# Packing the folded blocks of x into full partitions for row-tiled matmuls, and moving the last two groups of y to v directly

### What does this kernel compute?

```python
batch, seq, dim = (2, 3008, 256); d_ff = 2048
X = np.fft.rfft(x, axis=1); Xr, Xi = X.real, X.imag
Yr = Xr @ w_r - Xi @ w_i + b_r
Yi = Xr @ w_i + Xi @ w_r + b_i
Yr, Yi = (np.sign(Y) * np.maximum(np.abs(Y) - 0.01, 0.0) for Y in (Yr, Yi))
y = np.fft.irfft(Yr + 1j * Yi, n=3008, axis=1).reshape(6016, 256)
h = y @ w_in;  y = (h * np.cos(h)) @ w_out
h = y @ w_in2; y = (h * np.clip(h + 3.0, 0.0, 6.0) / 6.0) @ w_out2
```

### What was edited?

Four blocks of x make a quad, held in three tiles of 128 partitions: rows 0 to 63 of blocks 0 and 1, rows 0 to 63 of blocks 2 and 3, and the other rows (padded to 32) of all four. The folds run over 128 partitions, 12 tiles instead of 16 blocks, and six folded tiles are kept instead of four. `dft1` multiplies 64 or 32 rows at a time, each at its own row of the array (`tile_position`), into one PSUM bank for each block, and adds up the two parts of a block there; the moving operand has 95 or 93 columns. A group is now one batch of one quad, and the copies to `u` have another order of addresses. ScalarE copies its half of the last group after the first splits. Groups 10 and 11 of `y` aren't written to `y_spill`: one transfer for each frequency goes from 32 partitions of `y` to one partition of `v`, and the wait for `v_in[1]` stands ahead of `up1(0)` and `up1(1)`.

```diff
 ROWS = 2 * N2
 DC = DIM // P
 BC = BATCH * DC
-XBLOCKS = N2
-NG = XBLOCKS // 2
-FOLDS = 4
-HALVED = 2
+NG = N2 // 2
+NQ, XTILES = N2 // 4, 3 * N2 // 4
+FOLDS = 6
+HALVED = 3
+TOP = P // 2
+C1W = 96
 IDLE_PASSES = 10
 TAIL_PASSES = 8
 TOKENS = BATCH * SEQ
...
         v = r.place("v", [P, BATCH, ROWS, DIM], fp32)
         assert r.at <= w1_at
         early = Region(v_at)
-        xb = [early.place(f"xb{i}", [P, BATCH, 2, DIM], fp32) for i in range(XBLOCKS)]
+        xb = [early.place(f"xb{i}", [P, BATCH, 2, DIM], fp32) for i in range(XTILES)]
+        even = [early.place(f"even{i}", [P, BATCH * DIM], fp32) for i in range(2)]
+        odd = [early.place(f"odd{i}", [P, BATCH * DIM], fp32) for i in range(2)]
         assert early.at <= w1_at
         early = Region(w1_at)
-        even = [early.place(f"even{i}", [P, BATCH * DIM], fp32) for i in range(FOLDS)]
-        odd = [early.place(f"odd{i}", [P, BATCH * DIM], fp32) for i in range(FOLDS)]
+        even += [early.place(f"even{i}", [P, BATCH * DIM], fp32) for i in range(2, FOLDS)]
+        odd += [early.place(f"odd{i}", [P, BATCH * DIM], fp32) for i in range(2, FOLDS)]
         wmf = early.place("wmf", [P, DC * 2 * DIM], fp32)
         dt_at = w1_at + DT_CH * WCH * 4
         assert early.at <= dt_at
...
         ul = [f.place(f"ul{i}", [P, DC, 2 * P], f32r) for i in range(2)]
         ab_at = f.at
         ab = [f.place(f"ab{i}", [P, 2, DIM], fp32) for i in range(ABS)]
-        c1s = Region(f.at - 2 * DIM * 4).place("c1s", [P, 2, WIDE], fp32)
+        c1s = Region(f.at - 2 * DIM * 4).place("c1s", [P, 2, 2, C1W], fp32)
         brow = f.place("brow", [P, 2 * DIM], fp32)
         c2s = [f.place(f"c2s{i}", [P, WIDE], fp32) for i in range(2)]
         assert f.at <= nc.sbuf_usable_end
...
         consts_in, c1_in, idle_set = sem("consts_in"), sem("c1_in"), sem("idle_set")
         brow_zeroed, brow_in = sem("brow_zeroed"), sem("brow_in")
         x_half = [[sem(f"x_half{i}{b}") for b in range(BATCH)] for i in range(HALVED)]
-        x_in = {i: sem(f"x_in{i}") for i in range(HALVED, XBLOCKS)}
+        x_in = {i: sem(f"x_in{i}") for i in range(HALVED, XTILES)}
         folded = sem("folded")
         wm_hi, wm_lo = sem("wm_hi"), sem("wm_lo")
         dft1_done, u_act, u_dve = sem("dft1_done"), sem("u_act"), sem("u_dve")
...
             return 4 * ((group + 1) % 2) + j
 
 
-        def u_out(group, j):
-            b, c = divmod(j, DC)
-            return (u[:, b * FREQS:(b + 1) * FREQS, c, :].rearrange("p w (r n) -> p w r n", r=2)
-                    [:, :, :, 2 * group:2 * group + 2])
-
-
-        def u_in(group, j):
-            return bank[:, u_bank(group, j), 0:2 * 2 * FREQS].rearrange("p (n r w) -> p w r n", n=2, r=2)
+        def u_out(group, r):
+            quad, b = divmod(group, BATCH)
+            return (u[:, b * FREQS:(b + 1) * FREQS, :, :].rearrange("p w c (r n) -> p n (c r) w", r=2)
+                    [:, 4 * quad + r, :, :])
+
+
+        def u_in(group, r):
+            return bank[:, u_bank(group, r), 0:DC * 2 * FREQS].rearrange("p (k w) -> p k w", w=FREQS)
+
+
+        def band(r):
+            return r % 2 * 2 + r // 2
+
+
+        def fold_count(i, b):
+            return 2 * (HALVED * b + i) if i < HALVED else 2 * (HALVED * (BATCH - 1) + i)
 
 
         def unit(i):
...
             def load_x(i):
                 sp.dma_start(xb[i][:, :, :, :], x[i, :, :, :, :]).then_inc(x_in[i], 16)
 
-            for i in range(HALVED):
-                for b in range(BATCH):
+            for b in range(BATCH):
+                for i in range(HALVED):
                     sp.dma_start(xb[i][:, b, :, :], x[i, :, b, :, :]).then_inc(x_half[i][b], 16)
-            for i in range(HALVED, XBLOCKS - 3):
+            for i in range(HALVED, XTILES - 2):
                 load_x(i)
             sp.dma_start(wmf[:, :], w_mix).then_inc(consts_in, 16)
-            for i in range(XBLOCKS - 3, XBLOCKS):
+            for i in range(XTILES - 2, XTILES):
                 load_x(i)
             sp.wait_ge(brow_zeroed, 1 + BATCH)
             for t in (brow, brow_b[0], brow_b[1]):
...
                         sp.dma_start(v[FREQS:FREQS + 1, b, 0:N2, :],
                                      y_spill[lo * ROWS + N2:(lo + 1) * ROWS, :].rearrange("(w r) d -> w r d", w=1)).then_inc(v_in[b], 16)
 
+            def move_v(q):
+                sp.wait_ge(v_ready, copied(q) + pieces(q))
+                sp.wait_ge(v_extra, min(q + 1, LASTQ))
+                for e in range(slots(q)):
+                    for r in range(UP):
+                        at = (4 * q + e) * UP + r - FREQS
+                        sp.dma_start(v[at:at + 1, 1, :, :], y[r * ROWS:(r + 1) * ROWS, 4 * q + e, :]).then_inc(v_in[1], 16)
+
             for j in range(BR_CH):
                 load_w1(j)
             for q in range(LASTQ):
-                write_v(q)
                 if q < LASTQ - 1:
+                    write_v(q)
                     read_v(q)
+                else:
+                    move_v(q)
                 if q == 7:
                     sp.wait_ge(ab_ready, MID + 1)
                     for j in range(BR_CH, IT_CH):
...
                 sp.dma_start(x_spill[:, :, at:at + SPILL], xs[x_slot(pair)][:, :, :]).then_inc(spilled[x_slot(pair)], 16)
 
             spill(0)
-            write_v(LASTQ)
-            read_v(LASTQ - 1)
-            read_v(LASTQ)
+            move_v(LASTQ)
             for j in range(IT_CH, NWCH):
                 load_w1(j)
 
...
             pe.wait_ge(c1_in, 16)
 
 
-            def dft1(i, j, odds):
-                at = i % 2 * 2 * FREQS + odds * HALF
-                return pe.matmul(bank[:, u_bank(i // 2, j), at:at + WIDE], (even, odd)[odds][i % FOLDS][0:HALF, j * P:(j + 1) * P],
-                                 c1s[0:HALF, odds, :], start=True, stop=True)
-
-            for i in range(HALVED):
-                for b in range(BATCH):
+            def dft1(group, part, r, c, odds):
+                quad, b = divmod(group, BATCH)
+                i = (HALVED * quad + part) % FOLDS
+                if part < 2:
+                    first, count = r % 2 * TOP, TOP
+                else:
+                    first, count = band(r) * ROWS, ROWS
+                rows, n = slice(first, first + count), (HALF, N1 - HALF)[odds]
+                at, d = c * N1 + odds * HALF, b * DIM + c * P
+                return pe.matmul(bank[:, u_bank(group, r), at:at + n], (even, odd)[odds][i][rows, d:d + P],
+                                 c1s[rows, part // 2, odds, 0:n], start=(part < 2 and odds == 0 and c == 0), stop=(part == 2),
+                                 skip_group_check=(odds == 1 or c > 0), tile_position=(first, 0))
+
+            for group in range(NG):
+                quad, b = divmod(group, BATCH)
+                if group >= 2:
+                    pe.wait_ge(u_act, BC * (group - 1))
+                for part in range(3):
                     for odds in range(2):
-                        pe.wait_ge(folded, 2 * (BATCH * i + b) + odds + 1)
-                        for j in range(b * DC, (b + 1) * DC):
-                            mm = dft1(i, j, odds)
-                            if odds == 1 and i % 2 == 1:
-                                mm.then_inc(dft1_done, 1)
-            for i in range(HALVED, XBLOCKS - 1):
-                group = i // 2
-                if i % 2 == 0 and group >= 2:
-                    pe.wait_ge(u_act, BC * (group - 1))
-                for odds in range(2):
-                    pe.wait_ge(folded, 2 * HALVED * (BATCH - 1) + 2 * i + odds + 1)
-                    for j in range(BC):
-                        mm = dft1(i, j, odds)
-                        if odds == 1 and i % 2 == 1:
-                            mm.then_inc(dft1_done, 1)
-            pe.wait_ge(folded, 2 * HALVED * (BATCH - 1) + 2 * XBLOCKS)
-            for j in range(BC):
-                dft1(XBLOCKS - 1, j, 0)
-                dft1(XBLOCKS - 1, j, 1).then_inc(dft1_done, 1)
+                        pe.wait_ge(folded, fold_count(HALVED * quad + part, b) + odds + 1)
+                        for c in range(DC):
+                            for r in ((0, 1), (2, 3), (0, 1, 2, 3))[part]:
+                                mm = dft1(group, part, r, c, odds)
+                                if part == 2 and odds == 1 and c == DC - 1:
+                                    mm.then_inc(dft1_done, 1)
 
 
             def mix(s):
...
             for i in range(4, GROUPS):
                 unit_idft1(i)
             for n in range(2):
-                pe.wait_ge(v_out[n], 16 * (QUADS // 2))
+                pe.wait_ge(v_out[n], 16 * ((LASTQ - 1) // 2))
+            pe.wait_ge(v_in[1], 16 * (6 + (slots(LASTQ - 1) + slots(LASTQ)) * UP))
             up1(0)
             up1(1)
-            pe.wait_ge(v_in[1], 16 * 8)
             for i in range(GROUPS, UNITS):
                 unit_idft1(i)
 
...
             act.wait_ge(consts_in, 16)
```

(31 more changed lines are left out.)

### Where does the old version spend its time?

How to read it: one execution, slowest core, us unless ns; L and a number is a source line. 1 busy time by engine, 2 the same in 40 slices (tenths; PEclk the granted TensorE clock), 3 DMA queues, 4 the chain that set the end, 5 groups by cost and what they waited for, 6 DMA issues and landing times.

```text
span 1131.4 us, 18123 instructions
## 1 busy us (share of the span) xinstructions
PE 1123.2 (99%) x6302; PEld 943.3 (83%) x6302; DVE 785.0 (69%) x1113; ACT 821.9 (73%) x1403; POOL 748.9 (66%) x625
## 2 busy tenths in 40 slices
PE   9999999999999999999999999999999999999998
PEld 9877899888888888888888888888888888888898
DVE  7667647788888888888888877755555555555544
ACT  3333457879888888889898988677677677677664
POOL 0445358868868668668678999857558458557454
PEclk9999999999999999999999999999999999999999
DMA  9476983010020020010121310100200200200100
GB/s 364 166 132 133 178 248 130 15 56 1 1 75 1 1 75 1 26 51 1 38 75 38 94 56 1 53 22 0 75 1 1 75 1 1 70 1 1 38 1 33
DMA packets 33090, 65.91 MB, mean 58 GB/s; under 512 B 2716, under 2 KB 14236, under 8 KB 32682
## 3 DMA queue, kind: packets, MB, share of 16 engines
q1 hardware_dynamic: 32856, 64.63, 19.1%
q10 hardware_dynamic: 144, 0.12, 0.1%
HBM read 40.10 MB, written 24.64 MB: 57 GB/s over the span
## 4 chain that ended last, share of the span: by engine, by line
PE 97%; DMA 2%; SPq 0%; ACT 0%; issue 0%; DVE 0%
PE banks L769 42%; PE banks L747 37%; PE banks L725 3%; PE banks L705 3%; PE banks L576 2%; PE banks L615 2%; PE banks L616 2%; PE banks L622 2%; PE banks L676 2%; PE banks L641 2%; DMA v<-y_spill 1%; DMA y_spill<-y 1%; PE banks L658 1%; DMA xb<-in_x 1%; PE banks L738 0%; SPq L424 0%
## 5 line engine op out<-in xcount | busy, mean ns | idle before, releaser
L1618 POOL TENSOR_TENSOR gb_lo<-gb,gbh 128x512 fp32r<-128x512 f32 (+1 forms) x352 | 466.7, 1336 | 262.6 <-ACT gbh L1121 259.9
L769 PE MATMUL banks<-gb_lo,w1h 128*128 128x512 f32 (+1 forms) x704 | 272.4, 387 | 0.0
L769 PE MATMUL banks<-gbh,w_lo 128*128 128x512 f32 (+1 forms) x704 | 272.4, 387 | 0.0
L769 PE MATMUL banks<-gbh,w1h 128*128 128x512 f32 (+1 forms) x704 | 272.4, 387 | 0.0
L1121 ACT ACTIVATE gbh<-gb 128x512 fp32r<-128x512 f32 (+1 forms) x352 | 218.8, 621 | 72.3 <-DVE gb L1366 59.1
L1366 DVE SCALAR_TENSOR_TENSOR gb<-gb,banks 128x512 f32<-128x512 f32 (+1 forms) x144 | 97.0, 674 | 134.9 <-ACT gb L1114 134.9
L769 PEld LDWEIGHTS banks<-gb_lo,w1h 128*128 128x128 f32 x704 | 132.2, 188 | 26.0
L769 PEld LDWEIGHTS banks<-gbh,w1h 128*128 128x128 f32 x704 | 132.2, 188 | 25.9
L769 PEld LDWEIGHTS banks<-gbh,w_lo 128*128 128x128 f32 x704 | 132.2, 188 | 25.7
L1108 ACT ACTIVATE gb<-gb,half_pi 128x512 f32<-128x512 f32 x160 | 115.2, 720 | 33.7 <-DVE gb L1353 33.0
L747 PE MATMUL banks<-th,sh 128*128 128x512 f32 (+1 forms) x352 | 136.5, 388 | 0.0
(11 more groups left out here) (120 smaller groups left out, 1964.6 us busy)
## 6 DMA issues: line engine op xcount, KB each, us to landing
t<-x_spill SPq DMA_DIRECT2D x20, 512.0 KB, 4.7
w<-in_w_ff SPq DMA_DIRECT2D x32, 256.0 KB, 5.9
xb<-in_x SPq DMA_DIRECT2D x14, 512.0 KB, 11.4
x_spill<-xs SPq DMA_DIRECT2D x16, 376.0 KB, 7.1
y_spill<-y SPq DMA_DIRECT2D x11, 512.0 KB, 4.2
v<-y_spill SPq DMA_DIRECT2D x10, 512.0 KB
x_spill<-yt SPq DMA_DIRECT2D x10, 512.0 KB, 3.9
out_y<-yt SPq DMA_DIRECT2D x10, 512.0 KB, 3.1
```

The costliest lines, as they stand in the source:

```text
L769: mm = pe.matmul(bank[:, y_bank(tile) + c, 0:w], wt[:, at:at + P], a[:, 0:w], start=(p == 0 and e == 0 and n == 0), stop=(p == PAIRS - 1 a ...
L1618: pool.tensor_tensor(gbl[n % RING_G][:, 0:w], gb[n % RING_G][:, 0:w], gbh[n % RING_H][:, 0:w].bitcast(fp32), ALU.subtract).then_inc(b_gl, 1)
```

### How long did it take before?

| what | value |
|---|---|
| time, median of 3 runs | 1135.17 us (1134.95 to 1135.27) |
| time of the profiled execution | 1133.22 us, span 1131.4 us |
| PE (TensorE) busy | 1123.2 us, 99% |
| PEld (weight loads) busy | 943.3 us, 83% |
| DVE (VectorE) busy | 785.0 us, 69% |
| ACT (ScalarE) busy | 821.9 us, 73% |
| POOL (GpSimd) busy | 748.9 us, 66% |
| chain that ended last, by engine | PE 97%, DMA 2% |

### What was predicted before the run?

TensorE bounded the chain to the first mixing matmul; after the change VectorE's folds would set the pace. Gains of 4.8 us there and 0.4 us from the transfers sum to 5.2 us, giving 1130.0 us, range 1126.5 to 1134.0.

### Did it help?

The kernel now needs 1.1% more time.

The changed kernel takes 1150.41 us (median of 4 runs, 1147.5 to 1150.84), against 1135.06 us for the kernel before: a ratio of 1.0114, 95% interval 1.007 to 1.0157. It is slower by 15 us; the forecast was 1130.0 us. The profiled execution took 1150.28 us with a span of 1148.4 us, 17.0 us above the span before.

What follows compares the result with a forecast made beforehand.

Steps and rivals of the forecast that it cites:

- the term for the direct transfers: End of first stage: the 28 small transfers land near 143 us instead of 151.3, gaining 0.4 us.
- The first stage: Up to the first mixing matmul: overlapping matmuls and VectorE's folds setting the pace start it at 30.3 us, 4.8 us earlier.
- What follows is bound by TensorE and moves with it: After the first mixing matmul: TensorE bounds the work, so the 4.8 us gained before it carry through.
- The strongest way to slower: First transform: 512 weight loads don't overlap, 70 ns each; 36 us instead of 24, kernel 1145 us; slower overall 0.09.

### Why was the prediction wrong?

**The cause.** The kernel became 15 us slower because the last two groups of `y` reach `v` late. Each of their 28 frequencies goes from 32 partitions into one partition by a transfer of its own. The last lands at 162.4 us, where the way through DRAM had landed at 151.3 us, and TensorE waits 20.2 us instead of 0.9. With this move alone on the kernel before, the time was 1153.7 us (1134.8 without it); with everything but this move, 1134.5 us (1136.2 for the kernel before, run beside it); with the same transfers sent to DRAM rows, 1133.7 us and no wait for them.

**The step that failed** is the term for the direct transfers. The prediction had them land near 143 us and counted a gain of 0.4 us. From their release near 131 us that leaves 12 us, some 0.4 us a transfer; the prediction gave neither a price of an issue nor a rate for the data. The runs show what the two cost:

- Issuing is serial on one queue: 28 issues took 21.9 us, and 0.63 us each where nothing held them back. To DRAM, 28 of the same size took 14.4 us. With only issues binding (half the bytes, or neighbours kept apart) TensorE still waited 9.8 or 9.9 us.
- Data piled up behind them. With the DMA engines busy throughout, 42 to 60 GB/s moved, where 313 GB/s moved before in a stretch as busy, and the last transfer landed 10.1 us after its issue. Half the bytes brought that to 2.15 us, and keeping consecutive transfers 4 partitions apart to 2.85 us, at equal count and size. That saved 10 us of wait each and 10.4 and 8.3 us of time. The 28 transfers, 0.92 MB in the 32 us from 130.2 to 162.4 us, moved at about 29 GB/s. The Trainium skill, "SBUF — State Buffer", section "Door 1: The DMA port swizzle", says that runs of four partitions share one of 16 ports to the DMA engines, each good for 27.2 GB/s. By that rule transfers that follow each other into neighbouring partitions go through one or two ports; the rate and the gain from the order agree, though no run measured a port by itself.

**The wait also moved.** `y` now stays in use until the transfers have landed, so the wait stands ahead of the first two feed-forward steps, which used to fill that time; the prediction said so but priced it at nothing. In the idle time the granted clock fell to 0.50, the 1.2 GHz level, and those two steps took 5.95 us instead of 4.43 (145.96 to 150.39 us before). It adds up: TensorE is 1.5 us ahead when the inverse transform starts (123.12 against 124.65 us), waits 18.1 us more (20.2 against 0.9 and 1.2), loses 1.5 us to the clock and wins 1.1 us on the units. That gives 17.0 us, as in the profile.

**The first stage came out as forecast, but in part by luck.** The prediction said that matmuls in different row groups of the array overlap, that TensorE would then need about 2 us for a group, 16 us in all, and that VectorE's folds would set the pace until 26.3 us, with about 4 us of work behind them. The overlap is there: 47 ns an instruction (18.22 us for 384) instead of 113. The first mixing matmul moved from 35.14 to 30.80 us, where 30.3 was forecast. But a group took TensorE 3.03 us, 24.3 us for eight, and TensorE went on setting the pace. The folds were done at 23.7 us already. What stands in the chain behind the sixth group (four copies by ScalarE, 2.73 us, the rounding, 0.86 and 1.23 us, two copies by VectorE, 1.36 us, and the first split) took 6.85 us. A transform priced too low and a tail priced too short were made good by folds that ended early and by mixing that needn't wait for the last group. The Trainium skill, "TensorEngine Tiling (Array Packing)", section "PSUM Bottleneck", warns that after such a speedup the copies out of PSUM may become the limit. In this trace they come close to it and don't reach it: four copies take 2.83 us of the 3.03 us of a group, and ScalarE still waits about 0.2 us for TensorE each time.

**"What follows is bound by TensorE and moves with it" failed too.** In the changed kernel 1.5 of the 4.3 us were left when the inverse transform began: near 78 us TensorE stood 1.95 us in a gap that the profile puts down to nothing, and ran 82 to 84 us at half clock. The run to DRAM has the same gap (1.92 us), the packing alone has none there; what causes it wasn't tried. With the packing alone TensorE stayed 4.5 us ahead until the end of the first two feed-forward steps (145.89 against 150.39 us), and then waited 5.0 us for `v` instead of 0.9. There `y` went out to DRAM by one write after another, 7.7 to 9.1 us each, and `v` landed at 150.9 us, almost when it did before. In the profiled execution that left 0.4 us of the lead. The packing alone measured the same as before (ratio 0.9995, 0.9945 to 1.0045); its six shorter executions, 1130.3 to 1135.1 us, lie 3.4 us lower in the median than the shorter ones of before.

The strongest way to slower was looked for in the wrong place, in weight loads that don't overlap (1145 us, at 70 ns a load, a price that no row of the prediction shows; load and matmul together took 47 ns). The range of 1126.5 to 1134.0 left out that a transfer for which TensorE already waits 0.9 us has no room to get slower.

### What carries over to other kernels?

Before replacing a round trip through DRAM by many small transfers between partitions, price three things: the issues on one queue (here 0.63 us each), how many partitions the bytes go into at any one time, and what must wait until the source may be overwritten. If each transfer has to end in one partition, try an order in which consecutive ones go to partitions 4 apart; here that was worth 8 us (other distances weren't tried). And a stage that becomes earlier gains only as far as the next transfer that it waits for becomes earlier too.

### What did the runs show of the hardware?

- Transfers of 32 KB into single partitions, neighbours in succession, kept all DMA engines busy at 42 to 60 GB/s; in an order 4 partitions apart the last one landed 2.85 us after its issue instead of 10.11.
- An issue for a single-partition destination took 0.63 us also when the DMA engines were mostly idle (busy share 0.29 with half the bytes, 135 to 152 us), and 0.51 us on average with DRAM as the destination.
- After a wait of 5.0 us the granted clock went to 0.50 and stayed there for some 28 us of continuous fp32 matmuls (94 or 95 rows, 120 columns) in the kernel with the packing alone, and was back at full level by 180 us, after the next feed-forward matmuls had begun at 178.2 us. In the changed kernel, where feed-forward matmuls came first after a wait of 20.2 us (from 162.6 us on), it was at full level from 166 us on. What makes the difference wasn't tried.
- With matmuls in two or four row groups TensorE issued 8 instructions of 64 rows in 0.45 us and 16 of 32 rows in 0.52 us, 56 and 33 ns each (93 or 95 columns), where one of 95 rows and 120 columns took 113 ns.
- The same 376 columns cost ScalarE 864 ns instead of 493 and VectorE 809 instead of 540 when consecutive results are written 256 bytes apart, rather than in pairs side by side. (The order in which they are read from PSUM changed too, from spaced to consecutive; the two weren't tried apart.)
